# Attention: two heads' outputs turned as a pair, queries and keys turned whole and split afterwards

### Which function is being tuned?

```
# batch 2, heads 8, seq 768, head_dim 64, 16 clusters per head
q_assign = argmax(q_n @ c_n.T);  k_assign = argmax(k_n @ c_n.T)    # q_n, k_n, c_n: rows scaled to length 1
mask   = q_assign[:, None] == k_assign[None, :]
scores = where(mask, q @ k.T / sqrt(64), -1e9)
attn   = exp(scores - max(scores));  attn = attn / sum(attn)
out    = attn @ v                    # (batch, heads, 768, 64)
x      = out with heads side by side # (1536, 512)
logits = x @ w_gate                  # (512, 8), first mixture; both mixtures follow
```

### What was edited?

Four things change together.

- Queries and keys of a head are loaded side by side, turned as plain fp32 (six turns instead of twelve), copied out by ScalarE with the scale, and only then split by GpSimd, in two pieces of 4 and 2 tiles. Twelve smaller transfers build the tiles for the scores, instead of four. Cluster products are six fp32 products of 32 columns instead of twelve of fp32r.
- The two halves of an output are added before the turn: ScalarE moves the far half of `ps_o` to the other partitions, and VectorE adds it to the near half into `oT_pair`, whose partitions 0 to 63 belong to batch 0 and 64 to 127 to batch 1. One group of three products with 144 columns (`eye_pair`) then turns both batches of a head. The last pair of heads is still turned one by one.
- The order of work on all engines moves with it; the search constants are built after the loop on GpSimd instead of before the fourth head; VectorE writes the first head's key code.
- The opening differs: no row split before the first turns, other counts of filler products.

The diff, cut to its core:

```diff
+            def parts(at):
+
+                if not live(at):
+                    return
+                n, h, b = at
+                hi, lo = qkT_hi[b], qkT_lo[b]
+                for c in range(2):
+                    cs = tr_columns(c)
+                    sp.wait_ge(qk_split, 2 * n + c + 1)
+                    for a in range(2):
+                        sp.dma_start(khhT[b][a * D:(a + 1) * D, cs].bitcast(F32),
+                                     hi[D:P, cs].bitcast(F32)).then_inc(parts_in[b], 16)
+                    for dst, src in ((qcT[b][0:D, cs], hi[0:D, cs]), (kcT[b][0:D, cs], lo[D:P, cs]),
+                                     (qT[b][0:D, cs], hi[0:D, cs]), (qT[b][D:P, cs], lo[0:D, cs])):
+                        sp.dma_start(dst.bitcast(F32), src.bitcast(F32)).then_inc(parts_in[b], 16)
...
+            def low_piece(at, c):
+
+                n, h, b = at
+                cs = tr_columns(c)
+                at_least(pool, parts_in[b], 192 * h)
+                g.tensor_tensor(qkT_lo[b][:, cs], qkT[b][:, cs], qkT_hi[b][:, cs].bitcast(F32),
+                                ALU.subtract).then_inc(qk_split, 1)
+
+            def split_piece(at, c):
+
+                n, h, b = at
+                cs = tr_columns(c)
+                tiles = [P, TR_TILES[c], P]
+                pool.wait_ge(tr_copied, 2 * n + c + 1)
+                at_least(pool, parts_in[b], 192 * h)
+                g.tensor_tensor(qkT_hi[b][:, cs].rearrange("p (a m) -> p a m", m=P),
+                                qkT[b][:, cs].rearrange("p (a m) -> p a m", m=P),
+                                spread(ones_t[:, 0:TR_TILES[c]], 2, tiles), ALU.mult).then_inc(pool_hi, 1)
+                pool.wait_ge(pool_hi, 2 * n + c - 1)
+                low_piece(at, c)
...
+            turn(0, 0)
+            turn(0, 1)
+            with pool.Fori(1, H - 1) as h:
+                turn(h, 0)
+                turn(h, 1)
             search_constants()
-            split_head(1, 1)
-            with pool.Fori(2, H) as h:
-                split_head(h, 0)
-                split_head(h, 1)
...
             def copy_tr(at, c):
                 if not live(at):
                     return
                 n, h, b = at
-                src = tr_bank(n, c)
-                act.wait_ge(tr_full, 3 * n + c + 1)
+                act.wait_ge(tr_full, 2 * n + c + 1)
                 if c == 0:
-                    at_least(act, s_full, TPB * (n - 1))
-                    s.copy(kqT[b][:, 0:4 * P], src).then_inc(tr_copied, 1)
-                elif c == 1:
-                    s.copy(kqT[b][:, 4 * P:6 * P], src[:, 0:2 * P]).then_inc(tr_copied, 1)
-                    s.mul(kqT[b][:, 6 * P:8 * P], src[:, 2 * P:4 * P], SCALE).then_inc(tr_copied, 1)
-                else:
-                    s.mul(kqT[b][:, 8 * P:12 * P], src, SCALE).then_inc(tr_copied, 1)
+                    at_least(act, cl_full, n - 1)
+                    at_least(act, qk_split, 2 * n - 2)
+                s.activation(qkT[b][:, tr_columns(c)], tr_bank(n, c)[:, 0:TR_TILES[c] * P], ACT.Identity,
+                             scale=qk_scale[:]).then_inc(tr_copied, 1)
...
             def take_oT(at, u):
                 if not live(at):
                     return
-                U = 2 * at[0] + u
+                n, h, b = at
+                U = 2 * n + u
                 act.wait_ge(pv_full, U + 1)
-                at_least(act, bt_full, U)
-                s.copy(oT[:], ps_o[:, 0:HC]).then_inc(oT_done, 1)
+                if is_last(at):
+                    if b == 1:
+                        act.wait_ge(bt_full, PAIRS + u + 1)
+                    s.copy(oT[u][:], ps_o[:, 0:HC]).then_inc(oT_done, 1)
+                else:
+                    at_least(act, o_summed, U - 1)
+                    s.copy(oT_far[u][b * D:(b + 1) * D, :], ps_o[(1 - b) * D:(2 - b) * D, 0:HC]).then_inc(oT_done, 1)
...
+            def halves_sum(at, u):
+                if not live(at) or is_last(at):
+                    return
+                n, h, b = at
+                rows_b = slice(b * D, (b + 1) * D)
+                dve.wait_ge(oT_done, 2 * n + u + 1)
+                at_least(dve, bt_full, 2 * h + u - 1)
+                v_.tensor_tensor(oT_pair[u][rows_b, :], ps_o[rows_b, 0:HC], oT_far[u][rows_b, :],
+                                 ALU.add).then_inc(o_summed, 1)
+
+            def pair_out(at, u):
+                if not live(at) or is_last(at) or at[2] == 0:
                     return
                 n, h, b = at
                 dve.wait_ge(x_step, 2 * n + 2)
-                dve.wait_ge(bt_full, 2 * n + u + 1)
+                dve.wait_ge(bt_full, 2 * h + u + 1)
+                us = slice(u * HALF, (u + 1) * HALF)
+                v_.tensor_tensor(X[:].rearrange("p (b t) x -> p t b x", b=B)[:, us, :, bass.ds(h * XC, XC)],
+                                 ps_m[:, 0:HALF * B * XC].rearrange("p (j b c) -> p j b c", b=B, c=XC),
+                                 spread(rden[:, :, us].rearrange("p b j -> p j b"), 3, [P, HALF, B, XC]),
+                                 ALU.mult).then_inc(x_done, 1)
...
+            def far_keys(at):
+                n, h, b = at
+                dve.wait_ge(own_full, n + 1)
+                for i in range(2):
+                    src = ps_m[i * 32:i * 32 + C, 0:HC // 2]
+                    v_.tensor_scalar(kcT[b][D:D + C, i * HC:(i + 1) * HC], src.bitcast(BF16), FAR, None,
+                                     ALU.mult).then_inc(own_copied, 1)
...
+                past, now, soon, later = (near(h, b, d) for d in range(-1, 3))
+                opening = is_second(later[0])
                 max_tile(soon, 1)
+                pair_out(past, 1)
+                row_scale(now)
                 lo_half(now, 5, 1)
+                halves_sum(now, 0)
+                if opening:
+                    own_hits(later)
                 lo_half(soon, 0, 0)
                 max_tile(soon, 2)
-                rows_out(now, 0)
+                if opening:
+                    own_ones(later)
+                last_out(now, 0)
                 lo_half(soon, 0, 1)
                 max_tile(soon, 3)
                 lo_half(soon, 1, 0)
                 lo_half(soon, 1, 1)
                 max_tile(soon, 4)
-                if not is_second(later[0]):
-                    cluster_sums(later)
-                    own_cluster(later)
+                if not opening:
+                    own_hits(later)
+                    own_ones(later)
+                pair_out(now, 0)
                 lo_half(soon, 2, 0)
                 lo_half(soon, 2, 1)
+                halves_sum(now, 1)
                 lo_half(soon, 3, 0)
                 max_tile(soon, 5)
                 lo_half(soon, 3, 1)
                 lo_half(soon, 4, 0)
                 max_tile(later, 0)
-                rows_out(now, 1)
-                row_scale(soon)
+                last_out(now, 1)
...
-                if is_second(n):
-                    pe.wait_ge(second_split, 1 if c == 0 else 2)
-                elif c == 0:
-                    pe.wait_ge(rows_split, 3 * n + 1)
-                    at_least(pe, x_done, 2 * n - 4)
-                    if isinstance(n, int):
+                if c == 0:
+                    pe.wait_ge(qk_in[b], 32 * (h + 1))
+                    if not is_second(n):
                         at_least(pe, own_copied, 4 * n)
-                elif c == 1:
-                    pe.wait_ge(rows_split, 3 * n + 2)
-                    pe.wait_ge(tr_copied, 4 * n + 1)
-                else:
-                    pe.wait_ge(tr_copied, 4 * n + 3)
-                    at_least(pe, x_done, 2 * n - 3)
-                for j in range(4):
-                    t = 4 * c + j
-                    mm = t_.transpose(tr_bank(n, c)[:, j * P:(j + 1) * P].bitcast(F32R),
-                                      (k_rows, q_rows)[t // TPB][b][:, t % TPB].rearrange("p a d -> p (a d)"),
-                                      ident_r[:])
+                        at_least(pe, x_done, 2 * (h - 1))
+                elif not isinstance(n, int) or n > 1:
+                    pe.wait_ge(tr_copied, 2 * n + 1)
+                for j in range(TR_TILES[c]):
+                    mm = t_.transpose(tr_bank(n, c)[:, j * P:(j + 1) * P], raw_qk[b][:, 4 * c + j].rearrange("p a d -> p (a d)"), ident[:])
                 mm.then_inc(tr_full, 1)
 
             def clusters(at):
                 if not live(at):
                     return
                 n, h, b = at
-                pe.wait_ge(tr_copied, 4 * n + 4)
+                pe.wait_ge(tr_copied, 2 * n + 2)
                 c2 = 2 * C
-                cT = cenT[:].rearrange("p h a c -> p (h a c)")[:, bass.ds(h * c2, c2)]
-                for j in range(2 * TPB):
-                    src = (qT if j < TPB else kT)[b]
-                    mm = t_.matmul(cl_bank(n)[:, j * c2:(j + 1) * c2], src[:, (j % TPB) * P:(j % TPB + 1) * P], cT,
```

(167 more changed lines are left out.)

248 lines of the change are left out of this document (106 added, 142 removed).

### What does the profiler show before the change?

How to read it: one execution, slowest core, us unless ns; L and a number is a source line. 1 busy time by engine, 2 the same in 40 slices (tenths; PEclk the granted TensorE clock), 3 DMA queues, 4 the chain that set the end, 5 groups by cost and what they waited for, 6 DMA issues and landing times.

```text
span 1014.8 us, 18284 instructions
## 1 busy us (share of the span) xinstructions
PE 997.9 (98%) x6650; PEld 920.8 (91%) x6650; DVE 610.4 (60%) x1355; ACT 445.0 (44%) x862; POOL 425.1 (42%) x349
## 2 busy tenths in 40 slices
PE   8999999999999999999999999999999999999997
PEld 7889999999988999999999889999889998899996
DVE  6788888888867455556044445554486554455543
ACT  6888888888830111113342323323343323333220
POOL 4423233232201111112456757556567765575552
PEclk9999999999999999999999999999999999999999
DMA  5232323223155555556722121121222321221201
GB/s 138 78 78 71 84 72 85 78 79 83 31 126 183 184 182 182 182 182 202 249 81 84 42 84 66 60 84 55 71 63 83 125 83 42 83 73 53 83 1 63
DMA packets 87313, 99.63 MB, mean 98 GB/s; under 512 B 18096, under 2 KB 57040, under 8 KB 87248
## 3 DMA queue, kind: packets, MB, share of 16 engines
q1 hardware_dynamic: 84960, 92.38, 30.1%
q0 software_dynamic: 2288, 6.36, 1.9%
HBM read 79.81 MB, written 6.32 MB: 85 GB/s over the span
## 4 chain that ended last, share of the span: by engine, by line
PE 93%; DVE 2%; ACT 2%; POOL 1%; issue 1%; DMA 0%; POOLq 0%; DVEq 0%
PE ps_y L1569 10%; PE ps_y L1570 10%; PE ps_y L1568 10%; PE ps_h L1595 8%; PE ps_y L1610 8%; PE ps_h L1570 7%; PE ps_h L1568 7%; PE ps_h L1569 7%; PE ps_t L1449 6%; PE ps_s L1436 4%; PE ps_o L1463 3%; PE ps_o L1464 3%; PE ps_s L1437 3%; PE ps_m L1483 2%; PE ps_m L1410 2%; PE ps_m L1396 1%
## 5 line engine op out<-in xcount | busy, mean ns | idle before, releaser
L625 POOL TENSOR_TENSOR w_lo<-w_sum,w_hi 128x1792 fp32r<-128x1792 f32 x32 | 129.8, 4078 | 62.3 <-ACT w_hi L830 62.3
L1570 PE MATMUL ps_y<-b_lo,h_hi 128*128 128x512 f32 x384 | 149.7, 390 | 0.0
L1569 PE MATMUL ps_y<-b_hi,h_lo 128*128 128x512 f32 x384 | 149.7, 390 | 0.0
L1568 PE MATMUL ps_y<-b_hi,h_hi 128*128 128x512 f32 x384 | 149.4, 389 | 0.0
L1358 DVE SCALAR_TENSOR_TENSOR Y<-ps_y,ids_all,Y 128x512 f32<-128x512 f32 x84 | 63.0, 750 | 134.9 <-PE ps_y L1570 134.9
L1568 PE MATMUL ps_h<-x_hi,w_hi 128*128 128x384 f32 x384 | 128.6, 335 | 0.0
L1570 PE MATMUL ps_h<-x_lo,w_hi 128*128 128x384 f32 x384 | 128.5, 335 | 0.0
L1569 PE MATMUL ps_h<-x_hi,w_lo 128*128 128x384 f32 x384 | 128.4, 334 | 0.0
L631 POOL TENSOR_TENSOR b_lo<-b_raw,b_hi 128x2048 fp32r<-128x2048 f32 x16 | 74.0, 4627 | 116.0 <-ACT b_hi L837 116.0
L1009 DVE TENSOR_TENSOR p_lo<-ps_t,p_hi 128x384 fp32r<-128x384 f32 x192 | 100.0, 548 | 27.1 <-ACT p_hi L750 25.6
L1000 DVE TENSOR_REDUCE neg_max<-ps_s 128x1 f32<-128x768 f32 x96 | 91.3, 951 | 14.1 <-PE ps_s L1437 13.6
(11 more groups left out here) (241 smaller groups left out, 2217.3 us busy)
## 6 DMA issues: line engine op xcount, KB each, us to landing
w_sum<-in_moe_w_dram SPq DMA_DIRECT2D x64, 256.0 KB, 3.2
b_raw<-in_moe_w_dram SPq DMA_DIRECT2D x16, 1024.0 KB, 5.2
raw_a<-in_moe_w_dram SPq DMA_DIRECT2D x8, 1024.0 KB, 5.5
raw_b<-in_moe_w_dram SPq DMA_DIRECT2D x8, 1024.0 KB, 8.0
odd_a<-in_moe_w_dram SPq DMA_DIRECT2D x8, 1024.0 KB, 6.8
odd_b<-in_moe_w_dram SPq DMA_DIRECT2D x8, 1024.0 KB, 7.8
khhT<-kqT SPq DMA_DIRECT2D x32, 192.0 KB, 3.2
raw_k<-in_k_dram SPq DMA_DIRECT2D x16, 192.0 KB, 2.4
```

What stands on the lines that cost most here:

```text
L625: g.tensor_tensor(w_lo[t][:], w_sum[t][:, 1:8], w_hi[t][:].bitcast(F32), ALU.subtract).then_inc(wlo_done[t], 1)
L1568: t_.matmul(dst, w_hi, x_hi, start=first, stop=False)
L1569: t_.matmul(dst, w_lo, x_hi, start=False, stop=False)
L1570: return t_.matmul(dst, w_hi, x_lo, start=False, stop=last)
```

### What were the times without the change?

| what | value |
|---|---|
| time, median of 3 runs | 1015.95 us (1015.28 to 1016.54) |
| the profiled execution | 1016.57 us, span 1014.8 us |
| TensorE (PE) busy | 997.9 us, 98% |
| VectorE (DVE) / ScalarE (ACT) / GpSimd (POOL) busy | 610.4 / 445.0 / 425.1 us |
| PE share of the chain that ended last | 93% |
| VectorE, low part of 128x384 probabilities (L1009), mean | 548 ns |
| VectorE, sum of cluster products 128x384 (L968), mean | 548 ns |
| VectorE, 128x216 output into X (L1029), mean | about 377 ns |
| ScalarE, 128x384 accumulator copy (L759), mean | 483 ns |
| SyncE, issue of one 192 KB transfer | 0.34 to 0.46 us |

### Faster or slower?

Slower: a run takes 1.8% more time than it did.

| kernel | median us | range of the runs | ratio to before, 95% interval |
|---|---|---|---|
| before | 1016.25 | 1015.28 to 1016.96 | |
| changed | 1034.57 | 1033.20 to 1034.99 | 1.0179 (1.0161 to 1.0196) |

What follows compares the result with a forecast made beforehand. TensorE was taken to set the time in the attention stage. 1016 - 12 (TensorE's work) - 3 (search constants) - 1 (opening) + 4 (added waits) gives 1004 us, range 996 to 1013.

Steps and rivals of the forecast that it cites:

- a head's parts are twelve transfers, each some 0.4 us of issue: Against the gain: a head's parts become twelve transfers, some 0.4 us of issue each, behind GpSimd's split, where four went straight.
- 4 us, waits of some tenths per turn: Attention stage: 4 us taken back for VectorE's sums, the accumulator freed after two engines, ordered output turns and twelve transfers.
- this way to the slow side: Parts land after next head's first scores are due, or sum delays values, over 1.2 us a head: 1022 us; slower 0.12.
- VectorE waits in order for output turns: VectorE's queue in the attention stage: waits in order for output turns, part of the 4 us taken back, no separate size.
- That is -0.85 us a head, times 14 heads, -12 us.: TensorE per head: output turns -0.65 us, query and key turns -0.2, cluster products no gain; 14 heads give -12 us.
- VectorE's sums: VectorE, busy 33.95 us in 40, gains two 0.55 us sums a head, less the cluster sum: about 14.9 us in 16.3.
- The search constants: Built last on GpSimd: TensorE's 1.7 us wait for the fourth head's split and 1.5 us of low clock go, -3 us.
- The opening: Start of the kernel: may give 1 us, since VectorE copies the key half beside ScalarE.

### Why was the prediction wrong?

It predicted 1004 us; 1034.57 was measured. **The main cause is two new waits of TensorE in every pair of heads, one for a head's late parts and one for a shared PSUM bank (a part of the memory that TensorE writes its results to): with both mended the changed kernel took 1016.66 us, 17.9 less. Behind them stands a wrong rate of exchange: in this kernel, time saved on TensorE is hardly time saved.**

1. *A head's parts come too late for its first scores.* The step was "a head's parts are twelve transfers, each some 0.4 us of issue", taken back with the sums as "4 us, waits of some tenths per turn". Each issue took 0.60 us, 0.64 from one to the next, so the last of twelve was issued 7.0 us after the first, behind GpSimd's split of 1.04 and 1.29 us, which had stood in front of the turns and now stood between ScalarE's copy and the transfers. The scores waited 10.3 us for transfers between 60 and 300 us. With three of the twelve no longer awaited by the first scores, and all else as changed, the kernel took 1023.94 us, 10.6 less. The prediction named this way to the slow side, at 1022 us with a chance of 0.12 for all that is slower. The mechanism was right and its size was wrong. The 0.4 us came from the loads and the shortest move of the kernel before (0.34 to 0.46 us), while the same trace has 0.61 us for another move and 1.11 us for two; and no sum said when the last of twelve is issued.

2. *The pair's second output stands in front of the next queries and keys.* TensorE turns it after the first scores of a turn. The next turn of queries and keys needs the same PSUM bank and waits until VectorE has taken that output, and from there the path goes on through ScalarE, GpSimd and the transfers. The prediction mentioned that "VectorE waits in order for output turns", among the tenths. With this output turned at the start of a turn, VectorE's scaling of it moved along, and all else as changed, the kernel took 1025.63 us, 8.9 less. With both mended it took 1016.66 us against 1015.93 of the kernel before in the same runs. The two account for 17.9 of 18.3 us. The 12.7 us that are then still missing to 1004 are the next steps.

3. *"That is -0.85 us a head, times 14 heads, -12 us."* This step failed even where nothing held it back. It took busy time off TensorE's row and counted it as time, since TensorE was 99.9% busy and the chain ran through it alone. In the kernel before with two thirds of each output turn left out, 14 us of TensorE's work by count and 9.6 us by its busy time, the time fell by 1.4 us only, to 1014.82. TensorE then waited for ScalarE's exponentials instead: 3.5 us between 100 and 260 us, where it had no such wait. ScalarE and VectorE were busy 86% and 84% of that stretch, and work in a fixed order. The output turns stood just where ScalarE's cast, copy and exponential were being done. A chain through one engine says what ended last, not how close the next engine is behind. The changed kernel with both waits mended says the same: TensorE's busy time over the whole run is 11.3 us below that of the kernel before (986.6 for 997.9), near the predicted 12 (0.70 us a head from 100 to 260 us), and the time is no shorter. The size of the saving was thus nearly right, and its worth in time was the error. With the waits in place the saving was smaller as well: busy time per head fell from 17.14 us (159.71 in 160 us, 17.17 a head) to 16.68 (146.91 in 160 us, 18.17 a head), 0.46 us and not 0.85. Some groups grow when they start after a wait: four turns of queries and keys took 0.64 us behind the wait for the bank, and 0.45 us where that wait is mended.

4. *VectorE's sums.* The prediction put VectorE at 14.9 us in a turn of 16.3 and expected tenths. With the sums cut to 16 of 384 columns the kernel with both waits mended took 1012.49 us instead of 1016.66, so the sums are worth 4.2 us, against tenths. Put alone on the kernel before, the pairing made it slower, 1021.58 us: there VectorE was busy 141.28 of 160 us and its queue stood on the chain back to back.

5. *The search constants* were right: predicted -3 us, and alone on the kernel before -2.3 us (1014.03). The change holds this gain, so its own losses are larger than the 18.3 us show.

6. *The opening* was put at -1 us and lost time. The first scores start at 18.16 us instead of 16.35, after TensorE waited 2.34 us for the last query part, and the clock was 0.81 in the first 20 us instead of 1.00. The third head's cluster products are 4.6 us late. How much of this is the clock was not separated. More filler, together with a second issuing queue, raised the mean clock of these 20 us from 0.83 to 0.90 in the kernel with both waits mended, and did not help (1017.45 against 1016.66 us).

What stays open: whether the changed order could beat the kernel before once ScalarE or VectorE is relieved too. The 1012.49 us with most of the sums left out, 3.4 less than the kernel before, hint at it, but no such kernel with all outputs was tried. Nor was it separated whether the pair's second output cost its 8.9 us by its place on TensorE or by that on VectorE. The fastest complete kernel found is the one before with its search constants built last, 1014.03 us.

### What carries over to other kernels?

Before counting time saved on the busiest engine, look at how busy the next engines are and in what order they work. At 84 to 86% beside 99.9%, 14 us of work by count (9.6 us of busy time) taken off TensorE gave 1.4 us. When a change turns few large transfers into many small ones, count their issues in series up to the one that the consumer waits for, with the measured time of an issue of that kind, and let the consumer wait only for the parts that it needs first. When several uses share a PSUM bank, the place of each in the order is part of the cost: one output turned behind the first scores of a turn instead of at its start cost 9 us, and in another variant one misplaced turn cost 24 us of waits.

### What did the runs show of the hardware?

- The issue of a transfer on SyncE's queue is not one figure. A load of 192 KB of keys took 0.34 us to issue in the kernel before, where each row of the tile was written in one stretch, and 0.61 us in the changed one, where queries and keys are interleaved 64 by 64. That layout is not the whole cause: the load of the values, whose tile did not change, went from 0.38 to 0.59 us too. What else it depends on stays open. Moves between partitions took 0.60 us with 128 KB and with 64 KB alike, and 0.46 to 0.60 us with 192 KB in the kernel before.
- Halving a small move hardly shortened it. In the changed kernel from 100 to 180 us the moves into `khhT` landed 2.3 us after the start of their issue with 128 KB and 2.0 us with 64 KB (medians). In the kernel before, moves of 192 KB took 2.5 to 3.4 us. The Trainium skill, "DMA: Bandwidth & Descriptors", section "Anatomy of one DMA — SWDGE (gpsimd) path", gives a fixed part of about 2.0 us for each DMA on GpSimd's path. The moves here went by SyncE's queue, and their 2.0 and 2.3 us are near that figure. It is the issue in series that the sum has to have besides.
- A lower clock came behind waits of 2 us and more: in the variant whose output turns waited 2 us a head for ScalarE, the granted clock was 0.88 over 160 us, and matmuls of 0.17 us on the chain stood at 0.32 us behind such a wait. In the changed kernel one wait of 2.92 us, up to 89.56 us, was followed by a clock of 0.59 from 90 to 94 us, with matmuls of 0.32 us again. From 100 to 260 us, where no wait was longer than 1.35 us, it stayed at 1.00.
